# Expert weights loaded three units earlier, and slots' inputs turned ahead of a unit's pair transposes

**Trace summary.** The page is one execution under the profiler, slowest core; times in us unless marked ns, Lnnn a source line. Parts: engine busy times, 40 slices in busy tenths (PEclk is TensorE's granted clock), DMA queues, the critical chain, the costliest instruction groups (busy, mean ns, idle before and its releaser), DMA issues.

```text
span 281.1 us, 12919 instructions
## 1 busy us (share of the span) xinstructions
PE 257.3 (92%) x5417; PEld 201.1 (72%) x5417; DVE 159.0 (57%) x347; ACT 136.2 (48%) x331; POOL 128.0 (46%) x144
## 2 busy tenths in 40 slices
PE   5849689999999999999899999959999899999995
PEld 4638578888888888877565654435555499999995
DVE  1344546987978879776532413299662684354410
ACT  4536547878878888733421321220000855545541
POOL 4645445876867868621898873085440000000000
PEclk9797959999999999999999999979999999999999
DMA  7963628899999999879649999700000012222222
GB/s 243 369 197 102 211 64 283 318 332 371 353 336 382 367 337 390 312 255 397 247 127 331 381 412 404 259 0 0 0 2 1 0 56 87 84 100 96 84 86 84
DMA packets 28490, 59.44 MB, mean 211 GB/s; under 512 B 2480, under 2 KB 21552, under 8 KB 28464
## 3 DMA queue, kind: packets, MB, share of 16 engines
q1 hardware_dynamic: 28464, 59.11, 59.1%
HBM read 54.38 MB, written 4.72 MB: 210 GB/s over the span
## 4 chain that ended last, share of the span: by engine, by line
PE 77%; POOL 6%; DVE 4%; issue 4%; ACT 4%; DMA 2%; SPq 1%; POOLq 0%; DVEq 0%
PE bank L982 21%; PE cum L982 16%; PE xp L982 15%; PE sc L982 11%; PE bank L1058 5%; POOL kk L497 4%; PE bank L1095 3%; PE bank L1201 2%; ACT e_neg L574 2%; DMA w_in<-in_w_dram 2%; PE xp L1027 1%; PE xp L1201 1%; POOL cc L540 1%; PE sc L1246 1%; POOL q L556 1%
## 5 line engine op out<-in xcount | busy, mean ns | idle before, releaser
L497 POOL TENSOR_TENSOR kk<-rk_in,e_neg 128x512 f32<-128x512 f32 x24 | 28.4, 1184 | 34.2 <-ACT e_neg L574 34.2
L982 PE MATMUL bank<-g_hi,c_hi 128*128 128x384 f32 x96 | 32.1, 335 | 0.8 <-DVE g_lo L942 0.8
L982 PE MATMUL bank<-g_hi,c_lo 128*128 128x384 f32 x96 | 32.1, 334 | 0.0
L982 PE MATMUL bank<-g_lo,c_hi 128*128 128x384 f32 x96 | 32.1, 334 | 0.0
L540 POOL TENSOR_TENSOR cc<-c_row 128x512 f32<-128x512 f32 x24 | 27.6, 1149 | 9.4 <-ACT c_row L657 5.1
L503 POOL TENSOR_TENSOR rkT<-rk_in 128x512 f32<-128x512 f32 x24 | 30.7, 1281 | 2.4 <-DMA rk_in<-in_rk_dram 2.4
L734 ACT ACTIVATE o_sb<-bank,row_scale 128x384 f32<-128x384 f32 x24 | 14.0, 583 | 27.5 <-PE bank L982 27.5
L556 POOL TENSOR_TENSOR q<-bT,aT 128x512 f32<-128x512 f32 x12 | 16.1, 1345 | 22.5 <-DVE bT L909 11.6
L958 DVE TENSOR_TENSOR c_lo<-ccT_a,c_hi 128x512 fp32r<-128x512 f32 x18 | 12.5, 692 | 20.5 <-ACT c_hi L722 20.5
L510 POOL TENSOR_TENSOR z<-v_in,bon 128x384 f32<-128x384 f32 x24 | 20.0, 833 | 7.6 <-issue 4.9
L982 PE MATMUL cum<-wo_sb,qq 128*128 128x384 f32 x48 | 19.2, 525 | 3.4 <-DVE qq L926 3.4
(11 more groups left out here) (173 smaller groups left out, 602.2 us busy)
## 6 DMA issues: line engine op xcount, KB each, us to landing
rk_in<-in_rk_dram SPq DMA_DIRECT2D x24, 512.0 KB, 4.8
w_early<-in_moe_w_dram SPq DMA_DIRECT2D x12, 512.0 KB, 5.8
w_early<-in_moe_w_dram SPq DMA_DIRECT2D x8, 768.0 KB, 7.3
w_late<-in_moe_w_dram SPq DMA_DIRECT2D x4, 1536.0 KB, 10.4
w_early<-in_moe_w_dram SPq DMA_DIRECT2D x4, 1536.0 KB, 9.9
w_in<-in_w_dram SPq DMA_DIRECT2D x24, 192.0 KB, 4.1
v_in<-in_v_dram SPq DMA_DIRECT2D x24, 192.0 KB, 4.9
out_dram<-o_sb SPq DMA_DIRECT2D x24, 192.0 KB, 1.9
```

Of the source, the lines that this page charges most:

```text
L497: g.tensor_tensor(by_chunk(kk[:, n % 2]), by_chunk(rk_in[:, n % RKB, 1]), dec, ALU.mult).then_inc(kk_done, 1)
L982: return t_.matmul(o, lhsT, rhs, start=start, stop=stop, skip_group_check=True)
```

**Timings so far.**

| | before |
|---|---|
| median of 3 runs | 280.32 us (278.65 to 281.4) |
| profiled execution | 282.81 us |
| its span | 281.1 us |
| TensorE matmul busy | 257.3 us (92%) |
| VectorE busy | 159.0 us (57%) |
| ScalarE busy | 136.2 us (48%) |
| GpSimd busy | 128.0 us (46%) |
| granted TensorE clock, mean | 0.97 |
| DMA, all queues | 59.44 MB, mean 211 GB/s |

**Computes.**

```python
for t in range(S):
    cur = np.einsum('bhd,bhe->bhde', u[None] * kt, vt)
    y[:, :, t] = np.einsum('bhd,bhde->bhe', rt, state + cur)
    state = wt[:, :, :, None] * state + np.einsum('bhd,bhe->bhde', kt, vt)
# x: 3072 tokens x 384
logits = x @ phi                        # 384 x 32 slots
d = softmax of logits over the tokens
slot_input = d.T @ x
h = np.maximum(slot_input[e] @ w1[e], 0.0)   # w1: 8 x 384 x 1024
slot_out[e] = h @ w2[e]                      # w2: 8 x 1024 x 384
c = softmax of logits over the slots
x = c @ slot_out
out = (x @ w_a) * (x @ w_b) @ w_out          # 384 x 1536, 1536 x 384
```

**Change tried.** Piece i of the early experts' weights is issued with unit i + 1, not with unit i + 4, so the pieces go out with units 1 to 20, not 4 to 23. And TensorE turns the slots' inputs directly behind the transposes of unit 0; those of unit 1 come behind that, and those of unit 2 behind the hidden layer of expert 0. ScalarE's copies follow the same order: unit 0, the first hidden layer, unit 2.

```diff
@@ -423,9 +423,9 @@
                     load_rk_of(n + 5)
                 if n + VB - 1 < NT:
                     load_v_of(n + VB - 1)
-                if n >= NT - 5 * EZ:
-
-                    i = n - (NT - 5 * EZ)
+                if 1 <= n < 1 + 5 * EZ:
+
+                    i = n - 1
                     load_piece(i // 5, i % 5)
@@ -673,9 +673,9 @@
-            for n in range(3):
-                keep_products(n)
+            keep_products(0)
             hidden_out(0)
+            keep_products(2)
             for e in range(E):
@@ -1213,7 +1213,6 @@
             last.then_inc(pe_si, 1)
             pairs_back(0)
-            pairs_back(1)
             pe.wait_ge(si_part_done, 1)
             for kt in range(2):
                 mm(C1[:, kt * NS:(kt + 1) * NS], si_part[:, kt * P:(kt + 1) * P], stack_id[:, :])
@@ -1222,7 +1221,7 @@
             for g in range(4):
                 last = mm(RB[NS * g:NS * (g + 1), 0:1], stack_id[:, :], si_part[:, DM:XW])
             last.then_inc(pe_sisum, 1)
-            pairs_back(2)
+            pairs_back(1)
             pe.wait_ge(siz_done, 1)
@@ -1255,6 +1254,7 @@
             hidden(0)
+            pairs_back(2)
             pairs_back(3)
             for e in range(E):
                 hidden_back(e)
```

**Predicted.** The prediction took TensorE to set the pace, with gaps in the first round and almost no idle time behind the softmax gap. From 280.3 us, minus 0.6 plus 0.5 gave 280.2 us, range 278.0 to 282.8.

**Outcome.** The kernel now needs 1.0% more time.

Medians here are of all runs, and ratios with their intervals compare only the faster runs of each kernel, those within 1.5% of its fastest. In 18 runs of each, taken in turn, the changed kernel took a median of 284.66 us (281.73 to 289.32) and the kernel before 282.05 us (278.53 to 284.14). The ratio is 1.0105, with a 95% interval of 1.0073 to 1.0137: slower by about 1%, 2.6 us by the medians. The profiled execution of the changed kernel took 286.77 us, 2 us over its own median, with a span of 285.0 us against 281.1 us; its trace overstates the loss.

What follows compares the result with a forecast made beforehand.

Steps and rivals of the forecast that it cites:

- TensorE sets the pace in the first round, with gaps: First round of the attention loop: TensorE sets the pace, with gaps, one of 2.71 us called "issue" at 18.04 us.
- The shift removes nothing from the path: Early experts' loads are hidden already, so ending them three units sooner frees nothing TensorE waits for; no gain.
- 0.5 us for the three added pieces, as the DMA share there is only 0.43: First attention round: three added pieces may delay the units' loads or whatever ends the gaps; estimated loss 0.5 us.
- The slots' inputs turned ahead fill a gap of 0.66 us, worth 0.6 us: Behind the softmax: turning the slots' inputs fills TensorE's idle 0.66 us at unit 1's pair products; lasting gain 0.6 us.
- The sum: Whole kernel: 280.3 - 0.6 + 0.5 = 280.2 us, with a chance of 0.75 for within 1%.
- The strongest way to the other side: Added pieces lengthen first-round gaps by 3 us, more work at lower clock: 283.3 us; slower by over 1% had chance 0.15.

**Why the prediction was wrong.**

The main cause: the three pieces of expert weights (512 KB each) added to the first round of the attention loop delay the DMA packets that bring TensorE's next instructions, and TensorE stands still until they are there. In the traces six of these packets take 25.5 us from the first to the last where they took 21.5 us. At the two places where one of these pieces is under way as TensorE starts again behind a gap, the next packet comes 3.17 and 3.02 us after the restart and not 1.50 and 1.80 us, and two gaps in the middle of a group of matmuls grew from 0.16 to 1.76 us and from 1.02 to 2.69 us. (A gap's size alone is weak evidence: a kernel with the loads of before had 1.48 and 1.86 us there, behind a faster stretch of matmuls, with its packets 21.5 us apart as before.)

Runs with other loads agree:

- With the load shift alone the packets took 24 us and the kernel 285.35 us against 282.95 us for the one before, an interval that just holds no change (0.9994 to 1.0149).
- With two pieces for each of the three units the packets took 27.75 us and the kernel 288.00 us against 281.69 us, far outside the noise (1.0161 to 1.0347).
- With only 64 KB in each of the three transfers the packets took 21.75 us and the kernel 282.56 us against 281.69 us, which can't be told from no change (0.9985 to 1.0094).

Point by point:

- "TensorE sets the pace in the first round, with gaps." The gaps were seen, but not what ended them. The chain called 2.71 us of them "issue", so no semaphore and no data released them. In the DMA view an instruction packet lies 2.3 to 3.0 us ahead of the end of each of them, small or large: it holds for all 34 gaps of 0.1 us or more in TensorE's part of the chain between 17 and 45 us in the eight traces. The arrival of these packets sets the pace of most of this round, and not TensorE's own speed: with 110 of its matmuls at a clock of 1.00 in place of 0.62 (2.76 and 4.08 us) the packets still took 21.5 us.
- "The shift removes nothing from the path." Right: from the sixth packet to the end it is 241.6 us before and 241.0 us after, although the pieces end three units sooner, and 0.75 us of that stretch belongs to the other half of the change.
- "0.5 us for the three added pieces, as the DMA share there is only 0.43." This step failed. The share was a mean over 10.9 us. Within them, before the change, the DMA engines stood at 1.00 from 21 to 22 us, just ahead of the packet at 22.25 us, and at 0.00 from 23 to 25 us. The piece made the busy stretch longer, and the packet came at 24.25 us, 1.67 us later as counted from TensorE's restart. The term measures 2.4 us by the medians of the load shift alone, and 3.4 us if the 0.75 us that the other half gains in the traces is added to the loss of the whole (2.6 + 0.75).
- "The slots' inputs turned ahead fill a gap of 0.66 us, worth 0.6 us." The mechanism was right: the first hidden layer starts 1.31 us sooner behind unit 0's transposes (1.2 us had been said), and 0.75 us of that lasts up to the bilinear layer, in both traces with the new order. The times don't show it: that part alone took 0.46 us less than before by the medians, and 0.3% more by the faster runs, with an interval that holds no change (0.9987 to 1.0079).
- The sum was 280.2 us, no change; measured was a loss of 1.05%, 284.66 us. The strongest way to the other side had been named as longer gaps by 3 us in all, 283.3 us, with a chance too small. Part of the miss in absolute terms is the base: the three runs of the kernel before gave 280.32 us, the 18 runs beside the changed kernel 282.05 us.

The clock adds to this, but isn't the cause. Behind a gap the granted clock can be half: the same 246 matmuls took 6.48 us at 0.99 in the kernel before and 8.94 us at 0.65 in the changed one. But 110 matmuls ahead of them took 4.08 us at 0.62 before and 3.69 us at 0.71 after, and with the load shift alone the clock stood at 1.00 from 20 to 30 us while the packets still took 24 us. In the changed kernel's trace, though, 1.75 of the 4.0 us between its packets lie from the third to the fourth packet, along with the stretch at 0.65. How much of the 2.6 us is lower clock and how much is gap can't be separated by one trace for each kernel.

What stays open is why the packet waits for the piece. The Trainium skill, "DMA: Bandwidth & Descriptors", section "Queues, rings and completion order", says that a DMA engine takes its queues in turn, a packet at a time. By that rule a packet in another queue would pass between the piece's packets; the traces before and after show it at the tail of the busy stretch instead, 1.50 us behind TensorE's restart before (20.75 to 22.25 us) and 3.17 us after (21.08 to 24.25 us). With the load shift alone it did pass between them: the packet came at 20.50 us and the loads' queue stayed at 90% or more of the DMA engines from 20.75 to 22.75 us. Where the DMA engines did next to nothing else, it came 1.00 us behind the restart before (25.00 to 26.00 us) and 1.24 us after (42.76 to 44.00 us). When it was asked for isn't recorded, and no run here tried another queue for the pieces. Open too is the remainder of 1.1 and 0.9 us in the medians of the two kernels whose packets were back at 21.5 and 21.75 us: one interval just leaves out no change (1.0008 to 1.0110), the other holds it (0.9985 to 1.0094). So up to about 1 us of the loss may come in another way. And with the pieces of units 1 and 3 held back until the second and the fifth packet had come, the packets took 23 us and the kernel was still slower than before by 1.1% (1.0013 to 1.0205).

**What to carry to other kernels.**

In this kernel a loop's instructions came in its first round alone, and bulk loads of no urgency are best kept out of that: here the load shift cost about 2.4 us by the medians, and with nearly all bytes of its first three pieces moved to the end of the loop what was left, 0.9 us, couldn't be told from nothing. Where the chain of waits says "issue" in the middle of a group of matmuls, look for instruction packets in the DMA view ahead of the gap's end, and compare the packets' times, not the gaps: a slower engine hides the same wait. And read the DMA share in slices of a microsecond before adding a transfer: a mean of 0.43 hid a stretch at 1.00 just ahead of the packet that TensorE needed.

**What the runs showed of the hardware.**

- The packets, and the gaps behind them, are only in the first round. From 50 to 130 us, with the same matmuls in five more rounds and the hardware queue at a share of 89.2%, no packet came in queue q8 of the changed kernel; until 50 us there had been 7, of 0.11 MB together. The other seven traces show the same counts. From 50 to 130 us in the changed kernel:

```profile
q1 hardware_dynamic: 12031, 25.44, 89.2%
q14 instruction: 6, 0.05, 0.1%
```

- From the slice with the packet to the end of TensorE's gap it takes 2.3 to 3.0 us in all 34 gaps, for instance: 2.75 us at 18.00 us, 2.45 us at 31.25 us and 2.68 us at 35.50 us in the kernel before, 2.51 us at 40.25 us in the changed one. Each of these times is good to 0.25 us.
- The start alone spreads by 3.25 us: the first of the six packets came between 15.75 and 19.00 us in eight traces, ahead of anything in which the kernels differ, while the time behind the sixth lay between 240.2 and 241.6 us.
